# Four pairs of heads as one unit, queries and keys scaled in one instruction, a plain fp32 weight product

**Profile.** One profiled execution on the slowest core, in us unless ns is written; L12 is line 12 of the kernel. 1 busy time (PEld: TensorE's weight loads), 2 busy tenths in 40 slices (PEclk: granted clock), 3 DMA queues, 4 the chain that ended last, 5 costly groups with the idle time before them and its releaser, 6 DMA issues.

```text
span 1369.3 us, 26620 instructions
## 1 busy us (share of the span) xinstructions
PE 1277.5 (93%) x11888; PEld 1049.6 (77%) x11888; DVE 497.7 (36%) x874; ACT 284.1 (21%) x462; POOL 363.7 (27%) x290
## 2 busy tenths in 40 slices
PE   2878888889899999999999999999999999999999
PEld 2767666667677888888888888888888888888887
DVE  4764575866762222222222222222222222222222
ACT  1132212121211221111211111321112322222221
POOL 3546463645530121111331111522112411001000
PEclk9998999999999999999999999999999999999999
DMA  7376435272502353322442333444221201110100
GB/s 229 107 207 224 139 109 169 85 209 79 179 15 89 123 181 121 114 100 101 143 149 101 108 115 108 163 154 144 100 100 46 92 1 47 46 34 13 47 24 23
DMA packets 55555, 148.50 MB, mean 108 GB/s; under 512 B 6096, under 2 KB 25680, under 8 KB 55312
## 3 DMA queue, kind: packets, MB, share of 16 engines
q1 hardware_dynamic: 55440, 146.79, 32.4%
HBM read 107.40 MB, written 34.65 MB: 104 GB/s over the span
## 4 chain that ended last, share of the span: by engine, by line
PE 83%; DVE 6%; DMA 4%; SPq 3%; issue 2%; ACT 1%; POOL 0%; DVEq 0%; POOLq 0%
PE acc L956 12%; PE hps L956 12%; PE acc L958 12%; PE acc L957 12%; PE hps L958 11%; PE hps L957 11%; PE ring L977 4%; PE ring L957 2%; PE ring L958 2%; PE ring L956 2%; DVE state L835 1%; DMA kn_sb<-kn_in 1%; SPq L535 1%; DMA x_raw<-yT 1%; DMA raw<-w_out 1%
## 5 line engine op out<-in xcount | busy, mean ns | idle before, releaser
L917 DVE SCALAR_TENSOR_TENSOR h_lo<-hps,h_hi 128x512 fp32r<-128x512 f32 x192 | 132.4, 690 | 499.8 <-ACT h_hi L771 499.8
L956 PE MATMUL hps<-x_hi,w_half_hi 128*128 128x512 f32 x720 | 288.7, 401 | 5.6 <-issue 5.0
L958 PE MATMUL hps<-x_hi,w_half_lo 128*128 128x512 f32 x720 | 282.1, 392 | 3.5 <-issue 3.5
L957 PE MATMUL hps<-x_lo,w_half_hi 128*128 128x512 f32 x720 | 282.2, 392 | 0.0
L771 ACT ACTIVATE h_hi<-hps 128x512 fp32r<-128x512 f32 x192 | 114.8, 599 | 659.0 <-PE hps L958 658.7
L956 PE MATMUL acc<-h_hi,w_half_hi 128*128 128x512 f32 x576 | 228.6, 397 | 2.5 <-DVE x L942 2.5
L958 PE MATMUL acc<-h_hi,w_half_lo 128*128 128x512 f32 x576 | 225.9, 392 | 0.0
L957 PE MATMUL acc<-h_lo,w_half_hi 128*128 128x512 f32 x576 | 225.8, 392 | 0.0
L675 POOL TENSOR_TENSOR x<-weighted,x 128x512 f32<-128x512 f32 x54 | 68.2, 1294 | 412.7 <-DVE weighted L942 412.7
L956 PEld LDWEIGHTS hps<-x_hi,w_half_hi 128*128 128x128 f32 x720 | 136.1, 189 | 36.9 <-issue 7.5
L958 PEld LDWEIGHTS hps<-x_hi,w_half_lo 128*128 128x128 f32 x720 | 136.2, 189 | 28.8
(11 more groups left out here) (89 smaller groups left out, 1272.1 us busy)
## 6 DMA issues: line engine op xcount, KB each, us to landing
x_dram<-x SPq DMA_DIRECT2D x24, 768.0 KB, 3.7
qkf<-att_in SPq DMA_DIRECT2D x36, 448.0 KB, 6.9
x_hi<-x_dram_hi SPq DMA_DIRECT2D x18, 768.0 KB, 4.2
x_lo<-x_dram_lo SPq DMA_DIRECT2D x18, 768.0 KB, 5.8
x<-x_dram SPq DMA_DIRECT2D x18, 768.0 KB, 4.2
raw<-w SPq DMA_DIRECT2D x16, 768.0 KB, 4.6
p_bc<-probs_dram SPq DMA_DIRECT2D x24, 256.0 KB, 4.5
v_sb<-v_in SPq DMA_DIRECT2D x6, 768.0 KB, 7.0
```

Source lines behind the costliest of these rows:

```text
L917: eng.scalar_tensor_tensor(lo[:, :], hps[s % 2][:, :], 0.0, hi[:, :].bitcast(F32), ALU.max, ALU.subtract).then_inc(h_lo_done, 1)
L956: eng.matmul(bank, l_hi, r_hi, start=start, stop=False)
L957: eng.matmul(bank, l_hi, r_lo, start=False, stop=False)
L958: return eng.matmul(bank, l_lo, r_hi, start=False, stop=stop)
```

**Starting point.**

| | us |
|---|---|
| median of 3 runs | 1377.16 (1376.58 to 1379.98) |
| profiled execution | 1371.18 |
| its span | 1369.3 |
| PE (TensorE) busy | 1277.5 (93%) |
| DVE (VectorE) busy | 497.7 (36%) |
| ACT (ScalarE) busy | 284.1 (21%) |
| POOL (GpSimd) busy | 363.7 (27%) |
| mean load | 108 GB/s |

**Task.**

```python
f = 1 / (1 + exp(-f_logit))                       # attention, per head
for t in range(S):
    state = f[t][:, None] * state + outer(k[t], v[t])
    y[t] = q[t] @ state
x = y as (3072, 384)
p = probs / (sum(probs) + 1e-9)                   # 4 experts, all dense
x = sum(p[:, e] * (relu(x @ w1[e]) @ w2[e]) for e in range(4))     # 384 -> 1024 -> 384
out = (((x @ m2w1) * (x @ m2w2)) @ w3) @ w_out    # w3 1024x1024, w_out 1024x384
```

**Patch.** From tile 1 on the four pairs of a tile are one unit; tile 0 keeps two units of two pairs. One VectorE instruction scales queries and keys; GpSimd keeps only the product of f. `w34` uses plain fp32 operands straight from their own buffers, with no splits. The block states step over all pairs of a unit at once, in two instructions, after ScalarE has copied the updates out of the banks. Second-part attention is inserted after a fixed number of pieces per part. The tables, v, the diagonal inputs and the scores have one buffer each instead of two.

```diff
-    ATT_RATE = 0.5
+    PIECES_AFTER = [{"prepare": 4, "level": 3, "turn_k": 2, "update": 1, "state": 8, "y": 2, "tile": 0}] * 2 + [
+        {"prepare": 5, "level": 4, "turn_k": 2, "update": 1, "state": 9, "y": 3, "tile": 0}] * (NT - 2)
...
+        def units_of(t):
+            return [(t, 0, NP), (t, NP, PAIRS)] if t == 0 else [(t, 0, PAIRS)]
...
+                        elif did == "tile":
+                            later.append((part + 1, [("x_split", t, 1), ("x_split", t, 2)]))
+                            later.append((part + 2, [("x_store", t)]))
...
             def piece(what, *index):
...
                 steps.append((what, *index))
-                credit += ATT_RATE
-                if credit >= 1:
-                    credit -= 1
-                    run(att)
+                to_go -= 1
+                while to_go <= 0:
+                    t, did = next(att, (0, "end"))
+                    to_go = PIECES_AFTER[t].get(did, 1)
...
-            def scale_k(n, size):
...
-                eng.tensor_tensor(K[:, :, 0, :], K[:, :, 0, :], right.to_broadcast([ROWS, NP * TN // size, hb]),
-                                  ALU.mult).then_inc(k_scaled[n % 2], 1)
...
-                eng.tensor_tensor(Q[:, :, 1, :], Q[:, :, 1, :], left.to_broadcast([ROWS, NP * TN // size, hb]),
-                                  ALU.mult).then_inc(q_scaled[n % 2], 1)
...
+                faded_by = f[:, :, :, hb - 1:hb].rearrange("p m two i -> p two m i").to_broadcast([ROWS, 2, blocks, hb])
+                eng.tensor_tensor(parts, parts, faded_by, ALU.mult).then_inc(qk_scaled[ln], 1)
...
-                            eng.scalar_tensor_tensor(to, state_into(n, gi)[0:ROWS, pair, :], f[0:ROWS, pair, last:last + 1], added,
-                                                     ALU.mult, ALU.add).then_inc(state_done[n % 2], 1)
...
+                    eng.tensor_tensor(old, state_into(gi)[0:ROWS, p0:p1, :],
+                                      f[:, :, gi, HALF - 1:HALF].to_broadcast([ROWS, p1 - p0, D]), ALU.mult).then_inc(state_step[ln], 1)
+                    w.wait_ge(state_step[ln], state_value(t, gi) - 1)
+                    eng.tensor_tensor(new, new, old, ALU.add).then_inc(state_step[ln], 1)
...
-                    made = products(bank, w3_hi_sb[:, lc:lc + P], w3_lo_sb[:, lc:lc + P], wo_hi[:, rc:rc + DM], wo_lo[:, rc:rc + DM],
-                                    k == 0, k == FT - 1)
+                    made = eng.matmul(bank, w3_sb[ft % NW][:, k, :], wout_sb[:, k, :], start=k == 0, stop=k == FT - 1)
```

More of the change, by code:

```diff
@@ L50, in build @@
     W_ALL = W_A + W_B
-    assert ROWS == 64 + D and NQ * NP * 2 == H and NT * TN == N and W_A == W_B and TN == 512
+    assert ROWS == 64 + D and NHALF * NP * 2 == H and NT * TN == N and W_A == W_B and W_ALL == FT * DM and TN == 512
     SPLITS = 4
     SPLIT_W = W_ALL // SPLITS
-    NR, NH, NF, NS = 3, 3, 2, 3
+    NR, NH, NF, NW = 3, 3, 2, 3
     LAG = 2
@@ L96, in build @@
         x2_all = sb("x2", [P, 2, KT, TN])
-        weighted = sb("weighted", [P, KT, TN])
         p_bc = [sb(f"p_bc{i}", [P, TN]) for i in range(2)]
         h_r = [hi_lo(f"h{i}", [P, TN]) for i in range(NH)]
-        with ExitStack() as first_part_only:
[L103 to L112, removed]
+        raw = sb("raw", [P, W_ALL])
@@ new lines, in build @@
+        with ExitStack() as beginning_only:
+            wout_sb = sb_in(beginning_only, "wout_sb", [P, FT, DM])
+            w3_sb = [sb_in(beginning_only, f"w3_sb{i}", [P, FT, P]) for i in range(NW)]
+        w_half = [None, hi_lo("w_half1", [P, W_ALL])]
+        w_half[0] = hi_lo("w_half0", [P, W_ALL])
+        with ExitStack() as first_part_only:
+            fqk = [sb_in(first_part_only, f"fqk{i}", [P, 3, PAIRS, TN]) for i in range(2)]
+            scores = sb_in(first_part_only, "scores", [P, PAIRS * NC, 2, HALF])
+            k_turn = [sb_in(first_part_only, f"k_turn{i}", [P, NP, NC, ROWS]) for i in range(NHALF)]
+            states = sb_in(first_part_only, "states", [P, PAIRS, NG, D])
+            carry = sb_in(first_part_only, "carry", [P, PAIRS, D])
+            faded = sb_in(first_part_only, "faded", [P, PAIRS, D])
+            v_sb = sb_in(first_part_only, "v_sb", [P, NC, DM])
+            yT = [sb_in(first_part_only, f"yT{i}", [P, NP, TN]) for i in range(NHALF)]
+            qn_sb = sb_in(first_part_only, "qn_sb", [P, DM])
+            kn_sb = sb_in(first_part_only, "kn_sb", [P, DM])
+            diag = sb_in(first_part_only, "diag", [P, PAIRS, NC, 2])
@@ L128, in x2, with unit_parts @@
             return x2_all[:, u % 2, :, :]
-        def quad_parts(n, steps):
-            steps.append(("prepare", n))
-            yield
-            for li in range(NL):
[L136 to L148, removed]
+        def units_of(t):
+            return [(t, 0, NP), (t, NP, PAIRS)] if t == 0 else [(t, 0, PAIRS)]
+        def unit_parts(t, p0, p1, steps):
+            steps.append(("prepare", t, p0, p1))
+            yield "prepare"
+            for li in range(NL):
+                steps.append(("level", t, p0, p1, li))
+                yield "level"
+            halves_here = range(p0 // NP, p1 // NP)
+            for h in halves_here:
+                steps.append(("turn_k", t, h))
+                yield "turn_k"
+            for h in halves_here:
+                steps.append(("update", t, h))
+                if h == halves_here[-1]:
+                    steps.append(("state", t, p0, p1))
+                    steps.append(("diag_set", t, p0, p1))
+                yield "state" if h == halves_here[-1] else "update"
+            for h in halves_here:
+                steps.append(("y", t, h))
+                steps.append(("y_out", t, h))
+                if h == NHALF - 1 and t + 1 < NT:
+                    steps.append(("keep_state", t))
+                    if t + 2 < NT:
+                        steps.append(("unit_load", t + 2, 0))
+                        steps.append(("unit_load", t + 2, 1))
+                yield "tile" if h == NHALF - 1 else "y"
         def diag_parts(t, steps):
@@ L157, in diag_parts @@
                 yield
-                steps.append(("diag_mult", t, c))
-                yield
-                steps.append(("diag_sum", t, c))
         def attention(steps):
[L164 to L193, removed]
@@ L195, in first_weights @@
-        def first_weights(steps):
[L196 to L218, removed]
+            later = []
@@ new lines, in attention @@
+            part = 0
+            for t in range(NT):
+                waiting, live, age = units_of(t), [], 0
+                diags = diag_parts(t, steps)
+                steps.append(("v_load", t))
+                while waiting or live:
+                    if waiting and (not live or age >= 3):
+                        live.append(unit_parts(*waiting.pop(0), steps))
+                        age = 0
+                    age += 1
+                    for unit in list(live):
+                        next(diags, None)
+                        while later and later[0][0] <= part:
+                            steps.extend(later.pop(0)[1])
+                        did = next(unit, "end")
+                        if did == "end":
+                            live.remove(unit)
+                            continue
+                        part += 1
+                        if did == "y":
+                            later.append((part + 1, [("x_split", t, 0)]))
+                        elif did == "tile":
+                            later.append((part + 1, [("x_split", t, 1), ("x_split", t, 2)]))
+                            later.append((part + 2, [("x_store", t)]))
+                        yield t, did
@@ L219, in first_weights @@
+            for _, what in later:
+                steps.extend(what)
+                yield NT - 1, "end"
+        def first_weights(steps):
             for piece in range(SPLITS):
                 steps.append(("half_split", 0, piece))
-                yield
-            steps.append(("half_load", 1, 0))
-            steps.append(("half_load", 1, 1))
+            for ft in range(FT):
+                for part in range(W34_PARTS):
+                    steps.append(("w34", ft, part))
+                    yield
+                steps.append(("w34_out", ft))
+                if ft + NW < FT:
+                    steps.append(("w3_load", ft + NW))
+            steps.append(("w34_store",))
@@ L229, in first_part @@
             weights = first_weights(steps)
-            run(att)
-            run(weights)
             for step in count():
-                if step == 1:
-                    steps.append(("quad_load", 2))
-                if step == 5:
+                if step == 2:
+                    steps.append(("half_load", 0, 0))
+                    steps.append(("half_load", 0, 1))
+                if step == 8:
                     steps.append(("probs_load",))
-                if step == 15:
+                    steps.append(("unit_load", 1, 0))
```

(166 more changed lines are left out.)

388 lines of the change are left out of this document (157 added, 231 removed).

**Forecast.** TensorE was taken to set the end, so only its idle time and saved work count: of 62 us idle some 38 go, 4 more at the start, less 4 for the plain product, 1377 to 1339 us; 8 in 10 between 1303 and 1374.

**Outcome.** Change in run time: +2.8%.

The changed kernel is slower: 1419.08 us (1411.75 to 1419.35, three runs) against 1377.16 us, a ratio of 1.0282 with a 95% interval of 1.0227 to 1.0336. Its profiled execution took 1419.35 us, with a span of 1417.6 us.

What follows compares the result with a forecast made beforehand.

Steps and rivals of the forecast that it cites:

- the idle time: TensorE before the attention ends: 26.3 us idle in the first 34 us, then some 62 us, of which some 38 go.
- its own price of 6 to 8 us of stall per tile: Attention tiles: VectorE still stands behind loads, the last x split waiting for y; some 6 to 8 us stall per tile stay.
- the lost splits of `w_out` and `w3`: First part: splits on ScalarE and VectorE, which stood behind a 14.92 us load, go; 4 us won at the start.
- the plain weight product: First part: 64 longer instructions for 192; TensorE's difference 0 to +8 us, entered as 4 us lost.
- the first 34 us: Start of the kernel: TensorE idles 26.3 us there, and little of it was to come off.
- TensorE sets the end: Whole kernel: only TensorE's idle time and saved work move the end; after the attention every stretch is full.
- The joint scaling: Attention levels: one VectorE instruction for queries and keys over four pairs, 2.2 to 2.7 us, hidden behind 2.7 us dense pieces.
- VectorE's total: Attention: queries and keys together cost VectorE no more than queries before, if the slowdown beside GpSimd goes.
- The way to the other side: VectorE blocks 16 us or more in each of five tiles: 80 us stall replace 62, ending near 1395; slower 0.14.
- Fewer handovers: Attention from tile 1 on: half as many handovers, a reason given for less idle time, without its own size.

**Why the prediction was wrong.**

The forecast was 38 us faster, at 1339 us; the kernel became 42 us slower. **The main cause:** each tile from the second on begins with a row of waits in the engines' in-order queues, and each leaves TensorE idle. TensorE's idle time between 116 and 500 us, the stretch with the attention of the later tiles, rose from 41.1 to 67.9 us, and slower products behind such holes go with the rest of the loss. With three of these waits removed together (the diagonal inputs loaded ahead of the big loads, the next tile's sigmoid and first scaling done early, the x split put off by one part) the kernel took 1389.4 us instead of 1419.1: 30 of the 42 us by the medians, and a ratio to the kernel before of 1.0102 instead of 1.0282. Removed singly, the load order gave 10 us, which is within the spread of the runs, and the early preparation nothing; both together gave 14. Whichever wait goes, the next one takes most of its place.

**The step that failed first: the idle time.** The prediction counted 62 us of idle time between 34 us and the end of the attention and took 38 of them away, so that 24 were to be left. Counted in the same way, they became 78: 10.1 us up to 116 us and 67.9 us behind it. The sum did not fit its own price of 6 to 8 us of stall per tile either, which makes 30 to 40 us over five tiles. That price was worked out from the transfer of y, with the note that the diagonal loads are "single-buffered", and did not follow the order of the load queue. At the end of a tile 6 x 448 KB of f, q and k and 768 KB of v, 3.4 MB, are issued just ahead of the 192 KB of the diagonal input `kn`, and `kn` landed 11.1 to 12.9 us after its issue at four tile starts. On GpSimd the f product stands behind it, on VectorE the scaling behind that. A tile's start has two holes, which measured 3.8 to 4.7 us (for the sigmoid and first scaling, four tiles) and 6.4 to 7.3 us (for `kn`, three tiles; 4.4 us in one more), some 11 us together. The Trainium skill, page "DMA: Bandwidth & Descriptors", section "Queues, rings and completion order", states that each DMA engine takes descriptors in ring order; the trace agrees, with 12.29 us from issue to landing behind the big loads, and the wait of TensorE behind it (28.8 us in all) fell to 6.5 us when the small load was issued first.

**The step that was left out: the clock.** The sum priced idle time one for one. The trace shows the granted clock of TensorE at the lower of its two levels, 1.2 GHz, behind these holes: a dense product then takes 0.43 us instead of 0.23. In the stretch that is about 100 us at half clock (mean 0.87) against 23 us before (0.97). With idle products put into the holes, and all waits left, the clock was 0.95 in the trace, about 38 us at half clock, so some 62 of the 100 us belong to the holes. The time was then 1400.9 us, a ratio of 1.0204 instead of 1.0282; the intervals overlap, so the price of the slow clock, 11 to 18 us of the end time by this run and 21 us by the count of products, is known only roughly.

**The first part came out even, with both terms mis-sized.** The prediction put the lost splits of `w_out` and `w3` at 4 us won and the plain weight product at 4 us lost (0 to 8). The second part starts at 116.4 us, against 115.7 us before, so the net is close to the forecast's nothing, but by luck: the plain product kept TensorE busy for 51.8 us against 41.1 us for the three fp32r products, 10.7 us more and outside the range, and idle time in the first 116 us fell by 9.1 us (47.2 to 38.1). In the first 34 us it did not fall (26.3 to 28.0 us): VectorE, free of the splits, waits 14.3 us, until 29.5 us, for the first diagonal product, whose input comes in behind the weights, and then its preparation of the second half takes 9.20 us.

**What held.** TensorE sets the end, and after the attention both kernels run alike. The joint scaling takes 2.29 us at its median (estimated 2.2 to 2.7), and VectorE's total fell from 497.7 to 490.5 us. The way to the other side, VectorE standing in order at the x split and the diagonal sums with one unit live, 80 us of stall in place of 62, met the idle time (78 us); in the trace it is GpSimd that stands at the diagonal input, with VectorE behind it. It was taken for the unlikely case, and its 1395 us lacked the clock and the dearer weight product.

**Fewer handovers were worth little.** Half as many level steps was counted among the reasons for 38 us. With all four pairs in one unit a tile has one chain only. Going back to two units per tile, with the tiles still one after another and less dense work between the parts, took 1478.9 us; as two things changed in it, this run does not price the unit's size. What the old kernel had, and the new one gave up with its single buffers, is the overlap of one tile's end with the next one's start. That overlap was not put back by itself (the single buffers of the scores, the states and v do not allow it), so this part is argued from the waits and not shown alone.

**What stays open.** 12 to 14 us are left in the run with the three waits removed. Its trace shows a gap of 6.1 us in which dense work waits behind the early scaling in VectorE's queue, one of 4.8 us behind the later x split, 11.9 us of pauses within levels, and a clock of 0.91; which of them makes up how much of the rest was not separated. No run put more dense pieces at a tile's start, where the changed kernel has none between the last part of one tile and the first of the next, to see whether they would cover the holes.

**What to carry to other kernels.**

When buffers are halved to make units larger, write down for the moment of handover what stands in each in-order queue (loads, GpSimd, VectorE), and what else TensorE has to do until the last of them is through; a small load behind megabytes waits for them (here 192 KB behind 3.4 MB landed after 12.29 us, against a median of 3.5 us). Price a hole in TensorE's work by its length and by the slower products after it (here 0.43 us instead of 0.23 us each). And take waits that follow one another away together: here one alone gave nothing, because the next took its place.

**What the runs showed of the hardware.**

- A 112x1024 VectorE multiplication took 9.20 us, where the next one of this form took 1.21 us. GpSimd was at work from before its start, and ran four 128x768 subtractions in the meantime, back to back for 7.10 us. VectorE, then GpSimd, in the changed kernel (start us, us, engine, line, operation):

```profile
36.47 9.20 DVE L830 TENSOR_TENSOR fqk<-fqk 112x1024 f32<-112x1024 f32 x1
...
45.59 1.21 DVE L782 TENSOR_TENSOR fqk<-fqk 112x1024 f32<-112x1024 f32 x1
```

```profile
35.93 0.65 POOL L647 TENSOR_TENSOR fqk<-fqk 112x128 f32<-112x128 f32 x1
36.53 7.10 POOL L653 TENSOR_TENSOR w_half_lo<-raw,w_half_hi 128x768 fp32r<-128x768 f32 x4
43.59 0.98 POOL L639 TENSOR_TENSOR qn_sb<-qn_sb,kn_sb 128x384 f32<-128x384 f32 x1
```

  The VectorE instruction ends 1.1 us after GpSimd's row of work. The Trainium skill, page "SBUF — State Buffer", section "SBUF: two separate sides", states that the port pair shared by the two is an exclusive lock held for a whole instruction, so that one of them blocks; the trace agrees in that the VectorE instruction outlasted all of these GpSimd instructions, and no run here was made to separate the two.
- TensorE pauses in the middle of a level's 128 small products, for up to 3.5 us, with no semaphore behind them. They rose from 8.4 to 18.4 us when the 2.7 MB of f, q and k were issued during the levels instead of at the end of a tile. The traces show what ends them. One of the DMA queues carries nothing but instructions, 93 packets of 16 KB in an execution, which is one for every 127 of TensorE's 11824 products (queue 8 on the page of the changed kernel: packets, MB, share). Each of the 50 pauses of more than 0.7 us between 116 and 500 us that no semaphore ended, in the eight traces of this case, ends 1.2 to 1.6 us after one of these packets has landed; and many stand at the same place in the list of work, as the one after 3014 products in three of the runs. So what TensorE lacked in them was, as far as the traces tell, its next instructions. That the big loads make their packets late is suggested by the rise and shown by no run alone. The pause of 2.60 us in the run with the loads reordered and the early preparation (start us, us, what; its packet landed at 204.45 us):

```profile
q8 instruction: 93, 1.52, 0.4%
```

```profile
202.24 1.01 PE ring L963 x54
203.25 2.60 issue
205.85 2.12 PE ring L963 x74
```
